# Order and grain of one queue's weight loads in a fused attention, gated FFN and mixture-of-experts kernel

**Trace summary.** How to read it: one execution, slowest core, us unless ns; L and a number is a source line. 1 busy time by engine, 2 the same in 40 slices (tenths; PEclk the granted TensorE clock), 3 DMA queues, 4 the chain that set the end, 5 groups by cost and what they waited for, 6 DMA issues and landing times.

```text
span 421.6 us, 7386 instructions
## 1 busy us (share of the span) xinstructions
PE 403.9 (96%) x2637; PEld 335.9 (80%) x2638; DVE 238.3 (57%) x310; ACT 210.9 (50%) x293; POOL 95.7 (23%) x103
## 2 busy tenths in 40 slices
PE   7999999999999999999999969999988999999992
PEld 3888799887889987878788758888766887888882
DVE  4788739982004978686387232117783265656760
ACT  2334678670115765561557142226764275656750
POOL 3344872000000000027421022221121212203230
PEclk9999999999999999999999969999999999999998
DMA  8999900000520009555347942324886367593730
GB/s 292 405 413 414 378 2 2 0 2 0 200 100 0 2 0 382 217 201 163 119 159 248 405 155 75 100 98 171 336 287 233 128 250 281 161 397 116 260 99 27
DMA packets 29162, 76.68 MB, mean 182 GB/s; under 512 B 5007, under 2 KB 14991, under 8 KB 24784
## 3 DMA queue, kind: packets, MB, share of 16 engines
q1 hardware_dynamic: 25936, 67.79, 42.3%
q0 software_dynamic: 2912, 8.13, 6.5%
q10 hardware_dynamic: 288, 0.41, 0.3%
HBM read 62.94 MB, written 14.68 MB: 184 GB/s over the span
## 4 chain that ended last, share of the span: by engine, by line
PE 75%; DMA 14%; SPq 4%; issue 3%; ACT 1%; POOL 1%; DVE 0%; POOLq 0%; ACTq 0%; DVEq 0%
PE ps L1042 20%; PE ps L1045 20%; PE ps L1046 20%; DMA raw_w<-w_exp 5%; DMA xg<-x_rows,gnow 3%; DMA x_block<-xg 3%; PE ps L1074 3%; PE ps L1316 3%; PE ps L1095 3%; PE ps L1092 2%; DMA kv<-qkv 2%; PE ps L1141 1%; PE ps L1058 1%; SPq L397 1%; SPq L365 1%
## 5 line engine op out<-in xcount | busy, mean ns | idle before, releaser
L953 DVE TENSOR_TENSOR wx<-raw_w,wx 128x1024 fp32r<-128x1024 f32 x56 | 65.1, 1216 | 19.8 <-ACT wx L618 19.8
L972 DVE TENSOR_TENSOR hT<-ps,hT 128x512 fp32r<-128x512 f32 x34 | 23.5, 692 | 73.7 <-ACT hT L676 71.1
L618 ACT CAST wx<-raw_w 128x1024 fp32r<-128x1024 f32 x56 | 55.4, 1051 | 18.1 <-DMA raw_w<-w_exp 18.1
L1045 PE MATMUL ps<-wx,xT 128*128 128x512 f32 x136 | 55.3, 406 | 0.0
L1045 PE MATMUL ps<-wx,hT 128*128 128x512 f32 x136 | 54.7, 402 | 0.0
L1042 PE MATMUL ps<-wx,xT 128*128 128x512 f32 x136 | 53.9, 397 | 0.0
L1042 PE MATMUL ps<-wx,hT 128*128 128x512 f32 x136 | 53.8, 396 | 0.0
L1046 PE MATMUL ps<-wx,xT 128*128 128x512 f32 x136 | 53.6, 394 | 0.0
L1046 PE MATMUL ps<-wx,hT 128*128 128x512 f32 x136 | 53.2, 391 | 0.0
L1042 PE MATMUL ps<-x,win 128*128 128x384 f32 x128 | 43.2, 337 | 0.0
L1046 PE MATMUL ps<-x,win 128*128 128x384 f32 x128 | 42.8, 334 | 0.0
(11 more groups left out here) (165 smaller groups left out, 715.6 us busy)
## 6 DMA issues: line engine op xcount, KB each, us to landing
raw_w<-w_exp SPq DMA_DIRECT2D x28, 1024.0 KB, 8.5
qk<-qkv SPq DMA_DIRECT2D x7, 768.0 KB, 9.8
x_block<-xg SPq DMA_DIRECT2D x17, 256.0 KB, 2.1
xq<-x_block SPq DMA_DIRECT2D x68, 64.0 KB
raw_first<-w_exp SPq DMA_DIRECT2D x4, 1024.0 KB, 7.8
kv<-qkv SPq DMA_DIRECT2D x4, 768.0 KB, 11.2
x_rows<-x2n SPq DMA_DIRECT2D x11, 256.0 KB, 2.8
kv<-qkv SPq DMA_DIRECT2D x7, 384.0 KB, 10.7
```

What stands on the lines that cost most here:

```text
L618: nc.scalar.copy(wx[:, slot, 0, c], raw).then_inc(wx_hi[w], 1)
L953: nc.vector.tensor_tensor(wx[:, slot, 1, c], raw, wx[:, slot, 0, c].bitcast(F32), ALU.subtract).then_inc(w2_lo_dve if w else w1_lo_dve, 1)
L972: nc.vector.tensor_tensor(lo, psHT[:, 512 * a:512 * a + 512], hi.bitcast(F32), ALU.subtract).then_inc(hT_done, 1)
L1045: mm(o, ll, rh, start=False, stop=False)
```

**Timings so far.**

- median of three runs: 422.95 us (419.13 to 422.97)
- the profiled execution: 423.83 us, span 421.6 us
- TensorE busy: 403.9 us (96%)
- VectorE, ScalarE, GpSimd busy: 238.3, 210.9, 95.7 us
- mean granted TensorE clock: 0.989 of full speed
- chain that ended last: PE 75%, DMA 14%, of which raw weights 5%

**Task.**

```python
def _moe2_ref(x, w_gate, w_local, w1, w2):   # x: 2 x 768 x 512; w1: 8 x 512 x 1024; w2: 8 x 1024 x 512
    logits = np.einsum('bsd,de->bse', x, w_gate)
    local_gate = 1.0 / (1.0 + np.exp(-np.einsum('bsd,de->bse', x, w_local).squeeze(-1)))
    for b in range(B):
        prev_e = -1
        for s in range(S):
            fresh_e = int(np.argmax(logits[b, s]))
            if s == 0 or local_gate[b, s] < 0.5:
                e = fresh_e
            else:
                e = prev_e if prev_e >= 0 else fresh_e
            prev_e = e
            ls = logits[b, s] - logits[b, s].max()
            p = np.exp(ls)
            p /= p.sum() + 1e-09
            h = np.maximum(x[b, s] @ w1[e], 0.0)
            out[b, s] = p[e] * (h @ w2[e])
```

**Modification.** SyncE's expert loop is unrolled. In experts 0 and 1 the load of raw W1 of expert 3 moves from the end of expert 0 to behind the first rows' move of expert 1, so that raw W2 of expert 2 is queued ahead of it; raw W1 of expert 4 stays at the end of expert 1. From expert 2 on, raw W1 of expert e + 3 is queued right behind the first rows' move of expert e instead of behind the moves of all its blocks. Every raw weight load is four DMAs of 512 KB instead of two of 1 MB, each with a semaphore of its own, and ScalarE waits for the quarter that it casts.

```diff
--- before.py
+++ after.py
@@ -224,9 +224,9 @@
         win_in, wout_in = [sem(f"win_in{n}") for n in range(4)], sem("wout_in")
         k_in = [k0_in] + [sem(f"k_in{i}") for i in range(1, NP_)]
         decay_in = [decay0_in] + [sem(f"decay_in{p}") for p in range(1, NP_)]
-        raw_w1_in = [[sem(f"raw_w1_in{i}{a}") for a in range(2)] for i in range(2)]
-        raw_first_in = [[sem(f"raw_first_in{w}{a}") for a in range(2)] for w in range(2)]
-        raw_w2_in = [sem(f"raw_w2_in{a}") for a in range(2)]
+        raw_w1_in = [[sem(f"raw_w1_in{i}{n}") for n in range(4)] for i in range(2)]
+        raw_first_in = [[sem(f"raw_first_in{w}{n}") for n in range(4)] for w in range(2)]
+        raw_w2_in = [sem(f"raw_w2_in{n}") for n in range(4)]
 
         zeroed = sem("zeroed")
         made = sem("made")
@@ -362,9 +362,10 @@
             def raw(w, e, area, done, halves=(0, 1)):
 
                 for a in halves:
-                    sp.dma_start(area[:, 2048 * a:2048 * a + 2048],
-                                 w_exp[bass.ds(e, 1), :, w, 2048 * a:2048 * a + 2048].rearrange("e p n -> (e p) n")
-                                 ).then_inc(done[a], 16)
+                    for n in range(2 * a, 2 * a + 2):
+                        sp.dma_start(area[:, 1024 * n:1024 * n + 1024],
+                                     w_exp[bass.ds(e, 1), :, w, 1024 * n:1024 * n + 1024].rearrange("e p n -> (e p) n")
+                                     ).then_inc(done[n], 16)
 
             for t in range(TT):
                 if t == TT // 2:
@@ -403,10 +404,10 @@
                 sp.wait_ge(w2_lo_dve, 4 * e)
                 raw(1, e, raw_w2, raw_w2_in)
 
-            def raw_w1_next(e, s):
-
-                sp.wait_ge(w1_lo_dve, 4 * e + 7)
-                raw(0, e + 3, raw_w1[s], raw_w1_in[s])
+            def raw_w1_next(e):
+
+                sp.wait_ge(w1_lo_dve, 4 * e - 5)
+                raw(0, e, raw_w1[e % 2], raw_w1_in[e % 2])
 
             sp.wait_ge(x2_done, TT + 1)
             sp.wait_ge(gathered, 32)
@@ -417,25 +418,24 @@
 
             sp.wait_ge(w2_lo_pool, 2)
 
-            def expert(e, s, ahead):
+            def expert(e):
 
                 first, end = block_range(sp, e)
-                if not (isinstance(e, int) and e == 0):
-                    if ahead > 0:
+                if e > 0:
+                    if e + 1 < E:
                         raw_w2_next(e + 1)
                     step(first)
+                    if e == 1:
+                        raw_w1_next(3)
+                    elif e + 3 < E:
+                        raw_w1_next(e + 3)
                 rest(sp, first, end, step)
-                if ahead > 2:
-                    raw_w1_next(e, 1 - s)
+                if e == 1:
+                    raw_w1_next(4)
 
             sp.wait_ge(tables, 1)
-            expert(0, 0, 3)
-            with sp.Fori(1, E - 4, 2) as ee:
-                expert(ee, 1, 3)
-                expert(ee + 1, 0, 3)
-            expert(E - 3, 1, 2)
-            expert(E - 2, 0, 1)
-            expert(E - 1, 1, 0)
+            for e in range(E):
+                expert(e)
 
 
         @block.gpsimd
@@ -606,14 +606,12 @@
 
                 for n in pieces:
                     c = slice(4096 * w + 1024 * n, 4096 * w + 1024 * n + 1024)
-                    if n % 2 == 0 or n == pieces[0]:
-
-                        if isinstance(e, int) and e == 0:
-                            act.wait_ge(raw_first_in[w][n // 2], 16)
-                        elif w == 0:
-                            act.wait_ge(raw_w1_in[slot][n // 2], 8 * (e - slot) + 16 * slot)
-                        else:
-                            act.wait_ge(raw_w2_in[n // 2], 16 * e)
+                    if isinstance(e, int) and e == 0:
+                        act.wait_ge(raw_first_in[w][n], 16)
+                    elif w == 0:
+                        act.wait_ge(raw_w1_in[slot][n], 8 * (e - slot) + 16 * slot)
+                    else:
+                        act.wait_ge(raw_w2_in[n], 16 * e)
                     raw = raw_of(w, e, slot)[:, 1024 * n:1024 * n + 1024]
                     nc.scalar.copy(wx[:, slot, 0, c], raw).then_inc(wx_hi[w], 1)
```

**Forecast.** TensorE was taken to bound the kernel, idling in the expert loop only where ScalarE is late with the ReLU. The sum was 422.95 - 6.6 - 1 = 415.3 us, range 411.5 to 420.0.

**Outcome.** New time over old: 0.9855, so faster.

The kernel after the change takes 416.1 us (median of six runs, 415.56 to 416.73); the kernel before took 422.96 us in the six runs beside and ahead of it (419.13 to 423.49). Between the medians lie 6.9 us. The ratio of the two sets of runs is 0.9855, with a 95% interval of 0.982 to 0.9891: 1.5% faster.

The account below looks back on a forecast made before the run.

Parts of the forecast that it names:

- the pause: At expert 1's start TensorE stands still 3.92 us while ScalarE must cast two pieces of W2 before its ReLU; claimed to go.
- the load behind it: Raw W2 of expert 2, queued behind raw W1 of expert 3; claimed to go about 1.6 us earlier with 2 MB less ahead.
- the price: At expert 1's start, the idle time of TensorE and its slow clock afterwards, claimed to go: -6.6 us.
- slow matmuls: At expert 1, matmuls at 0.43 us instead of 0.23 until 251.70 us; claimed 2.7 us more to gain.
- The 238: At expert 1, the time (us) ScalarE can use W2's first quarters, claimed to be in by about 236.
- The second stall: At expert 3, TensorE idles 2.7 us (1.2 and 1.52); order unchanged, quarter semaphores start the first cast about 1 us earlier.
- milder way to slower: The later TensorE idle time grows by what expert 1's start gave back: about 419 us, called likelier, no separate chance.
- For experts 3 to 5: nothing.: W1 leaves up to 20 us earlier there, but TensorE has no wait to lose: no gain.
- The strongest way to slower: Unrolled SyncE and doubled issues delay row moves; TensorE waits 1 to 2 us at several experts: about 428 us; over 1% slower 0.07.

**Why the prediction was right.**

The forecast was 415.3 us with a range of 411.5 to 420.0; measured were 416.1 us, against 422.96 before. It named the pause, the load behind it and the price rightly; three smaller steps of it were off, and they are named below.

**The main cause.** The gain comes from one load that was moved: raw W2 of expert 2 (2 MB) no longer waits in SyncE's queue behind raw W1 of expert 3 (2 MB). With this order alone and the loads still in halves (SyncE's loop unrolled) the kernel took 415.64 us; with the order put back alone in the kernel after it took 421.71. The kernel before took 422.45 us beside them. Before, W2 was issued at 232.63 us and could be cast at 242.79; after, it was issued at 231.12 and cast from 236.10. ScalarE casts two pieces of it before the next ReLU, and TensorE waits for that ReLU: 3.92 us before, nothing after. The move also brings the gathered rows and a scatter forward, but before the change ScalarE waited for neither there: its 7.85 us of idle time ended with the weights, and its write of the output tile and its ReLU followed the casts without a wait.

**The size at expert 1.** The forecast was 3.92 us of pause and 2.7 us of slow matmuls, 6.6 us. It can be read off one distance: from TensorE's second transposes of expert 1's first block to its second ones of that expert's second block. That is 18.57 us before (233.20 to 251.77) and 11.82 after (232.82 to 244.64), 6.75 us less. The kernels in which W2 goes first all show 11.8 to 12.6 us, those in which it does not 17.3 to 18.6.

**How early ScalarE could use the load.** The forecast had the first quarters in by about 236 us, ahead of 238, when ScalarE could use them. They came at 236.10, as forecast, but ScalarE was free 1.53 us before, and its two casts waited 1.53 and 0.24 us. The 238 was wrong. It cost nothing, since the ReLU behind the casts then still waited 0.88 us for TensorE. The margin is thin: in the kernel with quarters and W1 of the later experts in its old place, a scatter held ScalarE's write of the output tile until 240.71 us instead of 239.17, that used it up, and TensorE paused 0.49 us.

**The clock.** In the kernel before, TensorE idled 3.92 us and its matmuls of 512 columns then started 0.43 us apart until 251.5 us, after that 0.23 us apart; the granted clock was 0.83 in the window from 240 to 260 us (0.54 from 246 to 252) and 1.00 there after the change. By the spacing (512 columns in 0.43 and in 0.23 us) these are the two levels, 1.2 and 2.4 GHz. The shorter pauses of the kernel before, 1.21 and 1.52 us, had no slow stretch behind them: the granted clock stayed at 1.00. How long the slow stretch lasts is not fixed: with the loads in quarters alone the pause was 3.71 us and matmuls were at full speed again 3.4 us after it, against 5.6 us in the kernel before. The Trainium skill, "TensorE: Matmul & The Clock Gate", Part 1, says that TensorE falls to half rate when it has been idle and, of a kernel's start, that the number of slow matmuls varies from run to run. The first agrees with these traces; behind a pause they show the second from kernel to kernel, with one trace of each. Runs of the kernel before go with it too: of 17 on one chip, the two fastest (419.45 and 419.86 us) had the highest granted clock, 0.995, and the slowest (424.47) the lowest, 0.986. So the 2.7 us of this term is the value of one execution, and by an estimate (0.009 of 420 us is 3.8 of the 5.0 us between them) much of the spread of the kernel before may be this term. It is a likely reason for the medians to differ by less than the profiled executions; that was not isolated.

**The queue.** Putting W2 first helped since a load waits for the one ahead of it in the queue: behind 2 MB, issued 2.5 us before, its first half came 10.1 us after its issue, with no weights just ahead 5.3 (the first quarter 5.0). The Trainium skill, "DMA: Bandwidth & Descriptors", under "Queues, rings and completion order", says that each DMA engine consumes the descriptors of a ring in order; the trace agrees with what that implies here.

**The second stall.** The forecast said that expert 2 has one block, so that W1 still stands ahead of W2 at expert 3 and only the quarter's semaphore helps, by about 1 us of 2.7. The order there is indeed unchanged, and ScalarE still idles 3.80 us for the load. TensorE's two waits fell from 2.73 to 0.81 us in the profiled execution, nearly twice the forecast. Quarters alone brought them to 1.39 us, about as forecast. But with W2 first and halves kept they summed to 1.79 us too, so the quarters are not all of it. SyncE's unrolled loop issued the four DMAs there in 2.79 us instead of 4.38, a likely reason that was not isolated. By the medians, too, quarters alone are worth nothing that can be told (420.94 us, interval of the ratio 0.994 to 1.002). What a quarter wins also depends on the place: at expert 1 quarters alone left 3.71 of 3.92 us, since two casts stand ahead of the ReLU and the second waited 1.24 us for its own quarter. The forecast's milder way to slower, that the second stall would grow by what the first gave back (419 us), did not happen.

**"For experts 3 to 5: nothing."** The forecast gave W1's earlier place there no gain and no cost. That there is no gain held: with W1 put back behind all blocks the kernel took 415.77 us. Not quite right by the trace. With W1 of expert 6 queued early, 2 MB move while a block's output is scattered; that scatter took 7.0 us to land instead of 2.8, ScalarE waited 5.60 us for it before it could write its output tile, and TensorE's next transposes came 9.30 us after the last ones instead of 8.63 in the kernel with W2 first and nothing else moved. That cost, 0.7 us in one execution, is too small for the medians to show. Four runs of the kernel with the whole new order in halves took 418.32 us on one chip and four took 415.73 on another, so a larger cost in some runs is not excluded. The forecast had looked for harm in the rows' moves, not in the scatter.

**What was luck.** In the profiled executions the gains were 6.75 us at expert 1 and 1.9 at the second stall, and the scatter took back 0.7. The forecast had 6.6, 1 and 0: the errors of the last two nearly cancel. And the profiled executions lie 8.3 us apart and the medians 6.9, one above and one below the forecast 7.6. The price at expert 1 is shown; that the total came within 0.8 us is in part chance.

**The strongest way to slower**, that the unrolled queue program and twice the issues would delay the rows' moves, did not happen: with the loop unrolled the kernel took 415.6 us in halves and 415.8 in quarters. At expert 1 SyncE spent 1.9 us on four issues where two took 0.8, and TensorE did not wait there.

**What to carry to other kernels.**

Rank the loads of one queue by when the bottleneck needs them through the engines between: here ScalarE was ready for W2 about 3 us after its issue and cast the W1 ahead of it some 60 us after its own, and the order of the two loads was worth nearly 7 us. When an engine works in program order, look at how many pieces stand ahead of the result that others wait for: a finer DMA pays only as far as the last of them comes earlier. And a pause of TensorE can cost more than its length: 3.9 us of waiting cost 6.7, while pauses of 1.2 and 1.5 us left the clock as it was. Before moving a load earlier, look also at the small transfers that it will run beside.

**What the runs showed of the hardware that was not expected.**

Two things. A load on SyncE's queue delays a scatter that GpSimd issues: with the first of 2 MB queued 1.4 us ahead of it, the scatter landed 7.0 us after its issue, and in the kernel in which no weight load was under way beside the same scatter after 2.8. Over a whole kernel the median from issue to landing of a scatter was 2.8 us before the change and 5.6 after it. And after pauses of nearly the same length (3.71, 3.78 and 3.92 us) the same block took 4.8, 6.0 and 5.9 us from its first to its second transposes, against 3.2 at full clock, so in these traces the slow stretch behind a pause has no one price.
